# A recurrent attention and two feed-forward layers on one core: the state's products moved to another slot, and the outputs' first products in another order

## What was changed

The state's products (`ST`) go to slot 3 for all five tiles, from slot 2 for the first tile and slot 1 for the others. In slot 3 they stand behind out block 0 and directly ahead of the first group of scores. VectorE's additions follow in slot 4, ahead of `begin(0)`. In the outputs, the products with 64 rows of the state are issued before those with 128 rows; so the `start` flag, which clears a bank's rows, moves to the first 64-row products of each bank.

```diff
-ST_SLOTS = (2, 1, 1, 1, 1)
+ST_SLOTS = (3, 3, 3, 3, 3)
...
             def y_of_state_both(b):
...
-                              q_c[:, b * PAIRS + pr, :], start=True, stop=False, skip_group_check=True)
+                              q_c[:, b * PAIRS + pr, :], start=False, stop=False, skip_group_check=True)
...
             def y_of_state_one(b, two):
...
-                                  start=False, stop=False, skip_group_check=True)
+                                  start=(two == 0), stop=False, skip_group_check=True)
...
                     pe.wait_ge(g_made, NF * n + Y_BLOCK)
-                    for batch in range(B):
-                        y_of_state_both(batch)
                     for batch in range(DUO):
                         for two in range(0, PAIRS, 2):
                             y_of_state_one(batch, two)
                             y_of_state_one(batch + DUO, two)
+                    for batch in range(B):
+                        y_of_state_both(batch)
                 y_batch(Y_BANK[b], b, True)
```

## What the kernel has to compute

```python
def attn(q, k, v, alpha):           # B, H, S, D = 4, 8, 768, 48, float32
    state = zeros((B, H, D, D))
    for t in range(S):
        state = alpha[:, :, t, :, None] * state + einsum('bhd,bhe->bhde', k[:, :, t], v[:, :, t])
        y[:, :, t] = einsum('bhd,bhde->bhe', q[:, :, t], state)

x = attn(...)                        # 3072 tokens x 384
h = x @ w_in;  x = (h - tanh(h)) @ w_out                                  # layer 1, 384 -> 2048 -> 384
h = x @ w_in2; out = (maximum(h, 0) + alpha2 * minimum(h, 0)) @ w_out2    # layer 2
```

## The kernel as it stood

| what | value |
|---|---|
| time, median of 3 | 927.98 us |
| span of the profiled execution | 927.6 us |
| TensorE matmuls busy | 906.6 us, 98% |
| VectorE busy | 564.7 us, 61% |
| ScalarE busy | 327.2 us, 35% |
| GpSimd busy | 210.3 us, 23% |
| TensorE's share of the chain that ended last | 96% |
| granted TensorE clock in all 40 slices | 9 (tenths, 9 is 90% or more) |

### One profiled run, no edit

How to read it: one execution, slowest core, us unless ns; L and a number is a source line. 1 busy time by engine, 2 the same in 40 slices (tenths; PEclk the granted TensorE clock), 3 DMA queues, 4 the chain that set the end, 5 groups by cost and what they waited for, 6 DMA issues and landing times.

```text
span 927.6 us, 22784 instructions
## 1 busy us (share of the span) xinstructions
PE 906.6 (98%) x9915; PEld 744.8 (80%) x9915; DVE 564.7 (61%) x724; ACT 327.2 (35%) x536; POOL 210.3 (23%) x193
## 2 busy tenths in 40 slices
PE   5799999999999999999999999999999999999998
PEld 4688788888888888878888888888888888888886
DVE  7898848656774776487344454565555555555553
ACT  6853634354344425433444521211211211212211
POOL 7654504332350434044214420000000000000000
PEclk9999999999999999999999999999999999999999
DMA  8532072034205312420072020100100100100000
GB/s 281 149 139 96 2 218 81 3 78 140 82 3 136 114 50 59 160 81 2 2 265 76 1 69 0 34 34 0 68 0 0 68 0 0 68 0 0 35 1 34
DMA packets 24965, 61.05 MB, mean 66 GB/s; under 512 B 3216, under 2 KB 11408, under 8 KB 22352
## 3 DMA queue, kind: packets, MB, share of 16 engines
q1 hardware_dynamic: 24672, 59.07, 20.5%
q10 hardware_dynamic: 208, 0.72, 0.3%
HBM read 46.15 MB, written 9.44 MB: 60 GB/s over the span
## 4 chain that ended last, share of the span: by engine, by line
PE 96%; issue 1%; DMA 1%; POOL 1%; ACT 1%; DVE 0%; POOLq 0%; DVEq 0%
PE ph L797 43%; PE acc L806 14%; PE acc L807 14%; PE acc L808 14%; PE ps L567 4%; PE ps L650 1%; DMA q_early<-q 1%; PE ps L561 1%; PE ps L554 1%; PE py L650 1%; POOL k_t L1351 1%; PE ph L650 1%; PE py L729 0%; PE ps L729 0%; PE ph L643 0%
## 5 line engine op out<-in xcount | busy, mean ns | idle before, releaser
L1012 ACT ACTIVATE g_hi<-g 128x512 fp32r<-128x512 f32 x192 | 121.2, 631 | 423.9 <-PE acc L808 335.8
L1271 DVE TENSOR_TENSOR g_lo<-g,g_hi 128x512 fp32r<-128x512 f32 x192 | 142.1, 740 | 193.7 <-ACT g_hi L1012 193.0
L806 PE MATMUL acc<-g_lo,w_hi 128*128 128x512 f32 x576 | 226.5, 393 | 0.0
L807 PE MATMUL acc<-g_hi,w_lo 128*128 128x512 f32 x576 | 224.3, 389 | 0.0
L808 PE MATMUL acc<-g_hi,w_hi 128*128 128x512 f32 x576 | 224.2, 389 | 0.0
L797 PE MATMUL ph<-x_hi,w_lo 128*128 128x512 f32 x573 | 164.4, 395 | 0.5 <-DVE w_lo L1246 0.5
L797 PE MATMUL ph<-x_hi,w_hi 128*128 128x512 f32 x576 | 162.1, 390 | 0.0
L797 PE MATMUL ph<-x_lo,w_hi 128*128 128x512 f32 x576 | 161.9, 389 | 0.0
L806 PEld LDWEIGHTS acc<-g_lo,w_hi 128*128 128x128 f32 x576 | 108.1, 188 | 23.7 <-DVE g_lo L1271 0.6
L797 PEld LDWEIGHTS ph<-x_hi,w_hi 128*128 128x128 f32 x576 | 108.0, 188 | 22.9
L808 PEld LDWEIGHTS acc<-g_hi,w_hi 128*128 128x128 f32 x576 | 108.1, 188 | 22.8
(11 more groups left out here) (156 smaller groups left out, 626.5 us busy)
## 6 DMA issues: line engine op xcount, KB each, us to landing
v_t<-v SPq DMA_DIRECT2D x6, 1024.0 KB, 6.3
a_t<-alpha SPq DMA_DIRECT2D x5, 1024.0 KB, 7.0
k_t<-k SPq DMA_DIRECT2D x5, 1024.0 KB, 5.2
x<-x_out SPq DMA_DIRECT2D x6, 768.0 KB, 8.0
x_in<-x SPq DMA_DIRECT2D x6, 768.0 KB, 4.9
kT<-trees SPq DMA_DIRECT2D x64, 64.0 KB, 2.0
q_w<-q SPq DMA_DIRECT2D x10, 384.0 KB, 5.7
out<-prob SPq DMA_DIRECT2D x5, 768.0 KB, 3.8
```

What stands on the lines that cost most here:

```text
L806: pe.matmul(acc[:, m, :], w_hi[:, f, part], g_lo[:, f % 2, :], start=(f == 0), stop=False)
L807: pe.matmul(acc[:, m, :], w_lo[:, f, part], g_hi[:, f % 2, :], start=False, stop=False)
L1012: act.activation(g_hi[:, f % 2, :], g[:, f % 2, :], ACT.Copy).then_inc(g_hi_made, 1)
L1271: dve.tensor_tensor(g_lo[:, f % 2, :], g[:, f % 2, :], g_hi[:, f % 2, :].bitcast(F32), ALU.subtract).then_inc(g_lo_made, 1)
```

## Expected

TensorE was taken to bound the kernel; joining less the out-block and q waits came to about 0, the outputs' order saved 0.5 us, plus a little for tiles without the q wait: 927.3 us, range 925.6 to 928.9.

## Measured

Slower: a run takes 1.6% more time than it did.

The kernel after takes 942.73 us (median of 5 runs, 942.38 to 946.34), the kernel before 927.98 us: 1.0162 times as long, 95% interval 1.0149 to 1.0175, or 14.8 us more. The prediction was 927.3 us.

The account below looks back on a forecast made before the run.

Parts of the forecast that it names:

- Only three things count: TensorE, busy nearly without a break: only idle time at product switches, a wait opened and a wait closed count; work unchanged.
- Joining saves about 0.33 us per tile: State's products and first scores on TensorE: joining the two stretches saves about 0.33 us per token tile, five times.
- 0.19 us off this: Out block 0 directly after the third in block: a TensorE wait of 0.19 us, leaving 0.14 us saved per tile.
- VectorE's additions ahead of the q products: Before the second group of scores: 2.3 us put in against 1.6 us slack; a wait of about 0.15 us remains.
- an estimate of 2.5: VectorE's q products, 3.10 us beside a busy GpSimd, would run later when it is idle, in an estimated 2.5 us.
- the strongest way to the other side: Q products not shorter: TensorE waits 0.7 us more in five tiles, about 930.0 us; slower by over 0.2%: chance 0.13.
- The outputs' new order saves 0.1 us per tile: Outputs: entering with 64 rows and going to 128 once saves 0.1 us per tile, 0.5 us in all.

## Looking back

### Why the prediction was wrong

**Main cause.** TensorE stops 9.5 us for instructions that are not there yet. They come by DMA in blocks of 256 (a small float32 product is four: two weight loads and two matmuls), and small products use up a block in 1.3 us. Where TensorE entered a block inside the joined stretch (the state's products directly ahead of the first scores), the next one ran 3.1 to 3.5 us later, so it stops in the middle of the scores, with all operands there: for 2.04, 1.86, 1.60 and 0.33 us in the first group of scores of tiles 1 to 4, 5.8 us together. The other 3.6 us are stops at such places in the second group of scores of tiles 3 and 4 (2.02 and 1.61 us), where nothing was joined. The one in tile 3 came, with the same 2.02 us, from moving VectorE's additions alone; which part of the change makes that of tile 4 is not shown. The rest of the loss is VectorE's delay itself and a lower clock, below.

That the place in the blocks decides is shown by four other kernels. Issuing the first scores twice, with VectorE's order as before, gave a stop of 1.9 to 2.4 us in each of five tiles. Moving only half of the state's products took 1.0019 times the time before, with no stop in a joined stretch. And 64 instructions without work ahead of everything made the kernel that has only the outputs' new order 8 us slower (935.61 against 927.22 us), while 256, a whole block, left its tiles as they were (83.9, 83.5, 83.5, 84.3 us).

**"Only three things count."** This is the step that failed. The prediction held that TensorE can lose time only at a switch between kinds of product, to a wait that a new order opens, or to one it closes. The supply of instructions was missing from the list, so its cost stood at nothing; the runs show 9.5 us. The profile before had one hint: 0.5 us of "issue" in the middle of a group of scores in tile 4, at a place that fits the same count of 256.

**Joining saves about 0.33 us per tile.** Right. In tile 1 the joined stretch without its stop takes 2.86 us against 3.14 us for the two, 0.3 us less. The prediction took 0.19 us off this, since an out block now follows its third in block at once; that is right too, the first three products of this block end about 0.17 us late in tile 1.

**VectorE's additions ahead of the q products: a wait of about 0.15 us per tile.** Right in kind, too small: the second step that failed. The q products did get shorter, as estimated (2.47 us for the pair against an estimate of 2.5), and TensorE still lost about 0.35 us in four of the five tiles. I had not followed the delay further. VectorE's second pair of q products then runs behind GpSimd's start and takes 5.00 us where it took 3.68, g of a later block comes late, and TensorE loses another 0.9 us (0.75 us as a wait, the rest as a late start). With the additions alone moved, tiles 1 and 2 grew by 1.4 us each, and the kernel by 8.4 us (ratio 1.0090, with the stop of 2.02 us and a lower clock in it, 3.7 us together). So more than half of the loss of 14.8 us can be had without joining anything. The prediction named a wait of 0.7 us per tile as the strongest way to the other side, with 930.0 us; by these tiles it is 1.4 us.

**The outputs' new order saves 0.1 us per tile.** Right, a little small. Alone it took 0.9984 times the time before (0.9975 to 0.9994), about 1.3 us; tiles 1 and 2 became 0.14 and 0.19 us shorter.

**The clock.** Not forecast. Behind the stop of tile 2 the granted clock fell to half, 1.2 GHz, for 3.4 us, a loss of about 1.7 us (half of the 3.4 us). Windows of the kernel after; the columns are the stretch, its length, the busy time of PE, PEld, DVE, ACT and POOL with the number of instructions, the granted clock, DMA share and GB/s:

```profile
228.00:230.00 2.00, 0.64 (x67) 0.53 (x53) 1.11 (x2) 0.63 (x1) 0.00 (x0) 1.00 0.00 0
231.00:233.00 2.00, 2.00 (x51) 1.68 (x38) 0.69 (x1) 1.54 (x2) 1.38 (x2) 0.74 0.03 8
233.00:235.00 2.00, 2.00 (x6) 1.52 (x6) 0.00 (x0) 0.77 (x1) 2.00 (x2) 0.50 0.00 0
235.00:237.00 2.00, 2.00 (x10) 1.60 (x9) 1.28 (x3) 0.60 (x1) 0.27 (x1) 0.91 0.00 0
```

**The sum.** For tiles 1 to 4: stops 9.5 us, waits for the q products 3 x 0.35 = 1.05 (tile 2 has none), late g 2 x 0.9 = 1.8 (tiles 1 and 2), the clock 1.7, the out block that follows at once 4 x 0.17 = 0.7; less 4 x 0.3 for joining, 0.3 for the outputs and 0.5 for the stop that the kernel before had in tile 4: 12.75 us. These tiles grew by 13.1 us. Taking single stretches from single traces, I would not expect it closer.

**What stays open.** What sets the time at which a packet starts. In tile 4 it started at 402.02 us, 0.7 us ahead of the first record of the block that was being entered, and the stop was 0.33 us; in tiles 1 to 3, where the block begins further inside the stretch, it started 1.04, 0.82 and 0.69 us behind it, and the stops were 2.04, 1.86 and 1.60 us. So instructions are asked for ahead of the engine by an amount that differs. How many it can be, no run measured.

### What to carry to other kernels

Count instructions as well as time. Where hundreds of small matmuls run in one stretch, leave big ones between them, so that no block of 256 instructions is entered and used up inside such a stretch before the next one comes (3.1 to 3.5 us here); joining two such stretches to save a switch of 0.3 us can cost 2 us. Where a profile shows "issue" in the middle of a group, number the engine's instructions and look whether the places agree modulo 256; if they do, any edit that adds or removes instructions moves them, and a gain or loss near 1% may come from that alone (here 8 us of 928). And when an engine's work moves, follow it past the first consumer, to the next pair that shares time with another engine.

### What the runs showed of the hardware that was not expected

- A block of 256 instructions (one packet of 16,384 bytes) ran 3.1 to 3.5 us after the one ahead of it was entered in the middle of small products; the transfer took 0.88 to 1.20 us of that, and 1.35 to 1.56 us passed between its end and the block's first record.
- A block entered right at the start of a stretch of small products was over in 1.26 us without a stop; the packet for its successor had started 1.95 us ahead of it.
- 64 instructions without work, in time in which TensorE had nothing to do, cost 8 us; 256 cost 23 us, 21.5 us of it ahead of the first tile's outputs.
- Instructions that wait on a semaphore long since raised follow each other on TensorE's sequencer about every 0.11 us (256 of them moved the first scores by 22 us). 52 of them behind each of four slots stopped TensorE for 1.5 to 3.7 us each time, so here they could not serve as padding.
- About 1.5 us after the end of the 1.86 us stop of tile 2, with small and then big products behind it, the clock fell to half for 3.4 us; after the 2.04 us stop of tile 1 it did not.
- VectorE's pair of 64x1024 products took 3.68 us when it began with GpSimd's pair and 5.00 us when it began 0.5 us behind it, and another such pair took 2.47 us beside an idle GpSimd.
